# Gate and value products of 1,920 tokens by a seven-product block identity, output products as a stage of their own

## What was changed

The first 384 tokens stay as they are. The other 1,920 form two pairs of halves (512 and 512 tokens, 448 and 448). A unit is one pair by 256 hidden columns of the gate or of the value weights: there are 12 units a pair, gate and value in turn. In a unit both operands are cut into 2 by 2 blocks (inner dimension 256 + 256), and the four blocks of the result come from seven products of sums and differences of blocks instead of eight products. The weights are loaded again for each unit, added by VectorE, rounded by ScalarE, and their low parts made by GpSimd. The hidden rows go to DRAM; after the 24 units they are loaded tile by tile (128 tokens), split, and multiplied by the output weights in 15 tiles of 36 matmuls.

The sizes and the buffers (XS and XL share their place, XH is one buffer for both pairs):

```diff
+HALVES = (512, 512, 448, 448)
+HALF_AT = [CH + sum(HALVES[:h]) for h in range(len(HALVES) + 1)]
...
+SEVEN = 7
+UNITS_S = 2 * NSTRIP
+WBUFS = 3
+X_ORDER = 0, 1, 4, 3, 5, 6, 2
...
+    hT_rows = nc.dram_tensor("hT_rows", [TT, P, KF, P], F32, kind="Internal").ap()
...
+        XS, XL = [], []
+        for p_, at in ((0, x1_at), (1, wo_hi_at + 4 * KF * D)):
+            w = HALVES[2 * p_]
+            XS.append(Region(at).take(f"XS{p_}", SEVEN, KD // 2, w))
+            XL.append(Region(at).take(f"XL{p_}", SEVEN, KD // 2, w, dt=F32R))
+        XH = Region(gv_hi_at).take("XH", SEVEN, KD // 2, WIDE, dt=F32R)
```

SyncE, the loads of the gated rows:

```diff
+            def load_h(i):
+                if i < 2:
+                    sp.wait_ge(used_x[2], 2 * UNITS_S - 2 + i)
+                elif i < 5:
+                    sp.wait_ge(used_x[2], 2 * UNITS_S)
+                    if i == 3:
+                        sp.wait_ge(c12_ready, 2 * UNITS_S)
+                        sp.wait_ge(hst_out[0], 32 * UNITS_S // 2)
+                else:
+                    sp.wait_ge(y_done, i - 2)
+                for u in range(2):
+                    sp.wait_ge(hst_out[u], 32 * (NSTRIP // 2) * (1 if SECOND + i < HALF_AT[2] // P else 2))
+                b = h_buf(i)
+                sp.dma_start(HR[b][:], hT_rows[SECOND + i]).then_inc(ht_in[b], 16)
```

GpSimd, the low parts, and its order of work:

```diff
+            def subtract_w(n):
+                b = n % WBUFS
+                firsts, _, last = raw_blocks(n % 2)
+                pool.wait_ge(w_hi_ready, 3 * n + 2)
+                g.tensor_tensor(WL[b][:, 0:2], firsts, WH[b][:, 0:2].bitcast(F32), ALU.subtract).then_inc(w_lo_ready, 1)
+                g.tensor_tensor(WL[b][:, 6], last, WH[b][:, 6].bitcast(F32), ALU.subtract).then_inc(w_lo_ready, 1)
+                pool.wait_ge(w_hi_ready, 3 * n + 3)
+                g.tensor_tensor(cols_of(WL[b], slice(2, 6)), cols_of(WS[b], slice(2, 6)), cols_of(WH[b], slice(2, 6)).bitcast(F32),
+                                ALU.subtract).then_inc(w_lo_ready, 1)
...
+            def subtract_x(p_, s):
+                wait_for_low(pool, p_, s)
+                g.tensor_tensor(XL[p_][:, s], XS[p_][:, s], high_of(p_, s).bitcast(F32), ALU.subtract).then_inc(x_lo_pool, 1)
...
+            def subtract_h(i):
+                b = h_buf(i)
+                pool.wait_ge(ht_hi, i + 1)
+                g.tensor_tensor(*(t[b][:].rearrange("p k c -> p (k c)") for t in (HL, HR)),
+                                HH[b][:].rearrange("p k c -> p (k c)").bitcast(F32), ALU.subtract).then_inc(ht_lo, 1)
...
+            subtract_w(0)
+            subtract_w(1)
+            for s in X_ORDER:
+                if s not in DVE_LOWS:
+                    subtract_x(0, s)
+            def unit(n):
+                if n + 2 < 2 * UNITS_S:
+                    subtract_w(n + 2)
+                if n in (2, 5):
+                    fold(2 + n // 5)
+                if n == UNITS_S - 2:
+                    for made, a, b in ((3, 5, 0), (4, 2, 3)):
+                        difference(1, made, a, b)
+                if n == UNITS_S - 1:
+                    for made, a, b in ((6, 1, 4), (5, 2, 5)):
+                        difference(1, made, a, b)
+                    for s in (0, 1, 5):
+                        subtract_x(1, s)
+                if n == UNITS_S:
+                    for s in (6, 2):
+                        subtract_x(1, s)
+                if n in (UNITS_S + 3, UNITS_S + 5, UNITS_S + 7):
+                    subtract_wo_again((n - UNITS_S - 3) // 2)
+            for n in range(2 * UNITS_S):
+                unit(n)
```

ScalarE, the high parts and the copies, and its order of work:

```diff
+            def round_x(p_, s):
+                act.wait_ge(xn_done, 8 * p_ + (4 if s < 2 else 8))
+                if s in T_MAKES:
+                    act.wait_ge(t_step, 4 * p_ + T_MAKES[s])
+                if p_ == 0:
+                    act.wait_ge(v_ready, done(2 * (s // 2) + 2))
+                else:
+                    act.wait_ge(used_x[s], UNITS_S)
+                nc.scalar.activation(high_of(p_, s), XS[p_][:, s], ACT.Copy).then_inc(x_hi_ready, 1)
...
+            def round_w(n):
+                b = n % WBUFS
+                firsts, _, last = raw_blocks(n % 2)
+                act.wait_ge(raw_in[n % 2], 16 * (n // 2) + 16)
+                if n >= WBUFS:
+                    act.wait_ge(used_x[2], n - WBUFS + 1)
+                else:
+                    act.wait_ge(v_ready, done((4, 8, KF)[n]))
+                nc.scalar.activation(WH[b][:, 0:2], firsts, ACT.Copy).then_inc(w_hi_ready, 1)
+                nc.scalar.activation(WH[b][:, 6], last, ACT.Copy).then_inc(w_hi_ready, 1)
+                act.wait_ge(w_added, 4 * n + 4)
+                nc.scalar.activation(cols_of(WH[b], slice(2, 6)), cols_of(WS[b], slice(2, 6)), ACT.Copy).then_inc(w_hi_ready, 1)
...
+            def copy_p1(n):
+                w = width_of(n)
+                act.wait_ge(used_x[0], n + 1)
+                if n >= 1:
+                    act.wait_ge(c11_ready, n)
+                nc.scalar.activation(p1c[:, 0:w], ps[:, A_BANK + n % 2, 0:w], ACT.Copy).then_inc(p1c_ready, 1)
...
+            def copy_u2(n):
+                w = width_of(n)
+                act.wait_ge(used_x[4], n + 1)
+                if n >= 2:
+                    act.wait_ge(c12_ready, n - 1)
+                nc.scalar.activation(u2c(n), ps[:, A_BANK + n % 2, 0:w], ACT.Copy).then_inc(u2c_ready, 1)
...
+            def copy_p5(n):
+                w = width_of(n)
+                act.wait_ge(used_x[3], n + 1)
+                if n >= 1:
+                    act.wait_ge(a_used, n)
+                nc.scalar.activation(c22[:, 0:w], ps[:, C_BANK + n % 2, 0:w], ACT.Copy).then_inc(p5c_ready, 1)
...
+            def round_h(i):
+                b = h_buf(i)
+                act.wait_ge(ht_in[b], 16 * ((i - 2) // 3 if i >= 2 else 0) + 16)
+                nc.scalar.activation(HH[b][:].rearrange("p k c -> p (k c)"), HR[b][:].rearrange("p k c -> p (k c)"),
+                                     ACT.Copy).then_inc(ht_hi, 1)
...
+            def unit(n):
+                copy_p1(n)
+                if n == 0:
+                    copy_y()
+                if n % 2 == 1:
+                    sigmoids(n - 1, (0, 1, 2))
+                copy_u2(n)
+                if n % 2 == 1:
+                    sigmoids(n - 1, (3,))
+                copy_p5(n)
+                if n + 2 < 2 * UNITS_S:
+                    round_w(n + 2)
+                if n == 2:
+                    squares(2)
+                if n == 4:
+                    root(2)
+                    squares(3)
+                if n == 7:
+                    root(3)
+                if n == UNITS_S - 1:
+                    for s in X_ORDER[0:5]:
+                        round_x(1, s)
+                if n == UNITS_S:
+                    for s in X_ORDER[5:]:
+                        round_x(1, s)
+            for n in range(2 * UNITS_S):
+                unit(n)
+            round_h(0)
+            round_h(1)
```

TensorE, the seven products, the output products, and their order:

```diff
+            def product(n, s, bank, start=False):
+                p_, w, b = n // UNITS_S, width_of(n), n % WBUFS
+                if n % UNITS_S == 0:
+                    pe.wait_ge(*low_count(p_, s))
+                for k in range(KD // 2):
+                    last = three(ps[:, bank, 0:w], (WH[b][:, s, k, :], WL[b][:, s, k, :]), (XH[:, s, k, 0:w], XL[p_][:, s, k, :]),
+                                 start and k == 0, k == KD // 2 - 1, not start)
+                last.then_inc(used_x[s], 1)
...
+            def firsts(n):
+                pe.wait_ge(w_lo_ready, 3 * n + 3)
+                if n < 2:
+                    pe.wait_ge(silu_ready, done(KF - 1 + n))
+                    pe.wait_ge(lo_ready, done(KF - 1 + n))
+                else:
+                    pe.wait_ge(a_used, n - 1)
+                product(n, 0, A_BANK + n % 2, True)
+                product(n, 1, B_BANK + n % 2, True)
...
+            def c21(n):
+                pe.wait_ge(c22_ready, n + 1)
+                product(n, 6, A_BANK + n % 2)
...
+            def c12(n):
+                pe.wait_ge(p5c_ready, n + 1)
+                product(n, 2, C_BANK + n % 2)
...
+            def rest(n):
+                pe.wait_ge(p1c_ready, n + 1)
+                product(n, 4, A_BANK + n % 2)
+                if n > 0:
+                    c12(n - 1)
+                if n < 2:
+                    pe.wait_ge(ysb_ready, done(n + 1))
+                else:
+                    pe.wait_ge(c_used, n - 1)
+                product(n, 3, C_BANK + n % 2, True)
+                pe.wait_ge(u2c_ready, n + 1)
+                product(n, 5, A_BANK + n % 2)
...
+            def later_rows(i, at={}):
+                b, bank = h_buf(i), later_bank(i)
+                if i == 0:
+                    pe.wait_ge(wo_low_ready, WO_PIECES)
+                    pe.wait_ge(a_used, 2 * UNITS_S - 1)
+                elif i == 1:
+                    pe.wait_ge(c_used, 2 * UNITS_S)
+                elif i < 4:
+                    pe.wait_ge(c_used, 2 * UNITS_S - 1)
+                else:
```

(211 more changed lines are left out.)

624 lines of the change are left out of this document (358 added, 266 removed).

## What the kernel has to compute

```python
rms = np.sqrt(np.mean(x * x, axis=-1, keepdims=True) + 1e-06)
xn = x / rms * rms_g
g = xn @ w_gate                            # [2304, 512] @ [512, 1536]
silu = g * (1.0 / (1.0 + np.exp(-g)))
val = xn @ w_val                           # the same shapes
return (silu * val @ w_out).astype(np.float32)   # [2304, 1536] @ [1536, 512]
```

## The kernel as it stood

| | |
|---|---|
| median of 3 runs | 808.36 us (807.14 to 810.7) |
| the profiled execution | 807.56 us, span 805.7 us |
| granted TensorE clock, mean | 0.998 |
| TensorE busy | 791.6 us (98%) |
| VectorE, ScalarE, GpSimd busy | 477.9, 297.7, 228.4 us |
| TensorE's share of the chain that ended last | 89% |
| TensorE busy from 225 to 490 us (265 us) | 265 us |
| TensorE busy from 490 to 570 us (80 us) | 76.91 us |
| a load of 1,024 KB, issue to landing | 7.1 us (xraw), 7.6 us (raw_out) |

### One profiled run, no edit

How to read it: one execution, slowest core, us unless ns; L and a number is a source line. 1 busy time by engine, 2 the same in 40 slices (tenths; PEclk the granted TensorE clock), 3 DMA queues, 4 the chain that set the end, 5 groups by cost and what they waited for, 6 DMA issues and landing times.

```text
span 805.7 us, 13861 instructions
## 1 busy us (share of the span) xinstructions
PE 791.6 (98%) x4500; PEld 680.4 (84%) x4501; DVE 477.9 (59%) x931; ACT 297.7 (37%) x640; POOL 228.4 (28%) x234
## 2 busy tenths in 40 slices
PE   9999999999999999999999999999999999999996
PEld 8989999888888888888888898888888888888885
DVE  7889646746655487645766478826226536464351
ACT  7989733121131211312122212435334534543431
POOL 5585999026000260004300000052920110110100
PEclk9999999999999999999999999999999999999999
DMA  7998870020000300002000030335353643755100
GB/s 214 306 308 291 316 277 1 0 92 1 1 0 1 105 0 1 1 0 92 1 1 0 1 123 34 111 99 204 134 182 132 250 155 131 259 195 192 55 15 26
DMA packets 42169, 86.80 MB, mean 108 GB/s; under 512 B 6462, under 2 KB 14910, under 8 KB 41600
## 3 DMA queue, kind: packets, MB, share of 16 engines
q1 hardware_dynamic: 35600, 75.41, 27.1%
q0 software_dynamic: 3360, 10.40, 3.8%
q10 hardware_dynamic: 3152, 0.26, 0.3%
HBM read 72.54 MB, written 14.30 MB: 108 GB/s over the span
## 4 chain that ended last, share of the span: by engine, by line
PE 89%; DVE 6%; issue 2%; DMA 2%; ACT 1%; SPq 0%; DVEq 0%; ACTq 0%; POOLq 0%
PE ps L1195 26%; PE ps L1197 26%; PE ps L1196 26%; PE ps L1128 3%; DVE ps L1628 2%; PE ps L1349 2%; PE ps L1163 2%; PE ps L1148 1%; DMA kt<-kT 1%; PE ps L1267 1%; PE ps L1122 1%; DVE ps L1599 1%; ACT h_hi L927 1%; ACT pr L867 1%; DVE ssq L1500 0%
## 5 line engine op out<-in xcount | busy, mean ns | idle before, releaser
L1195 PE MATMUL ps<-xn_hi,GV_hi 128*128 128x512 f32 (+1 forms) x384 | 144.8, 377 | 0.0
L1197 PE MATMUL ps<-xn_hi,GV_lo 128*128 128x512 f32 (+1 forms) x384 | 144.4, 376 | 0.0
L1196 PE MATMUL ps<-xn_lo,GV_hi 128*128 128x512 f32 (+1 forms) x384 | 144.3, 376 | 0.0
L1628 DVE CUSTOM_DVE_ANT_0 ps<-ysb,wrb 128x512 f32<-128x512 f32 x120 | 88.8, 740 | 15.4 <-ACT ysb L932 1.6
L927 ACT ACTIVATE h_hi<-ps 128x512 fp32r<-128x512 f32 (+1 forms) x60 | 33.3, 555 | 170.8 <-DVE ps L1599 170.8
L921 ACT ACTIVATE sig<-ps 128x512 f32<-128x512 f32 (+1 forms) x60 | 33.3, 555 | 158.7 <-PE ps L1197 134.2
L1195 PE MATMUL ps<-Wo_hi,h_hi 128*128 128x512 f32 x216 | 84.4, 391 | 2.1 <-DVE h_lo L1601 2.1
L1197 PE MATMUL ps<-Wo_hi,h_lo 128*128 128x512 f32 x216 | 84.5, 391 | 0.0
L1196 PE MATMUL ps<-Wo_lo,h_hi 128*128 128x512 f32 x216 | 84.5, 391 | 0.0
L1196 PEld LDWEIGHTS ps<-xn_lo,GV_hi 128*128 128x128 f32 x384 | 72.1, 188 | 11.7
L1195 PEld LDWEIGHTS ps<-xn_hi,GV_hi 128*128 128x128 f32 x384 | 72.1, 188 | 11.5
(11 more groups left out here) (193 smaller groups left out, 1527.4 us busy)
## 6 DMA issues: line engine op xcount, KB each, us to landing
EW_raw<-w SPq DMA_DIRECT2D x32, 1024.0 KB, 7.4
vt<-vW SPq DMA_DIRECT2D x16, 512.0 KB, 5.2
kt<-kT SPq DMA_DIRECT2D x47, 96.0 KB, 4.6
qraw<-qT SPq DMA_DIRECT2D x15, 288.0 KB, 4.3
xT_rows<-xo SPq DMA_DIRECT2D x12, 288.0 KB, 3.4
raw_out<-w_out SPq DMA_DIRECT2D x3, 1024.0 KB, 7.6
xraw<-xT_rows SPq DMA_DIRECT2D x3, 1024.0 KB, 7.1
y_rows<-ysb SPq DMA_DIRECT2D x3, 1024.0 KB, 5.0
```

The source lines that it names most:

```text
L1195: nc.tensor.matmul(out, a_hi, b_hi, start=start, stop=False)
L1196: nc.tensor.matmul(out, a_hi, b_lo, start=False, stop=False)
L1197: return nc.tensor.matmul(out, a_lo, b_hi, start=False, stop=stop)
L1628: v.tensor_tensor_reduce(out=ps[:, MISC, :], in0=ysb[c][:, t, :], in1=wrb[:, e, :], scale=1.0, scalar=0.0, op0=ALU.mult, op1=ALU.add, accu ...
```

## Measured

Change in run time: +18.2%.

The changed kernel takes 955.41 us (953.1 to 956.8, 4 runs) against 807.92 us (807.14 to 810.7, 4 runs): a ratio of 1.1816, 95% interval 1.1792 to 1.184. It is 147 us slower.

A forecast was written before the change was run, and what follows sets the result against it. TensorE was taken to bound the stage, issuing matmuls without a gap. Against 30.5 us saved stood 33 us of new waits (15 + 5 + 8 + 3 + 2); forecast 810 us, range 794 to 825.

The forecast's parts named there:

- 30.5 us of matmuls saved: Gate and value products of 1,920 tokens: seven products instead of eight take 135 matmuls of 512 columns off TensorE's path.
- 33 us of new waits: Waits TensorE did not have before, over the whole kernel: 15 + 5 + 8 + 3 + 2 us.
- the term for VectorE in the units: Units 5 to 11: VectorE has 7.5 us of work in 9.5, plus 14 us of norms and reciprocals; 3 us late.
- the start of the second pair of halves: Unit 12: starts 10 us late behind GpSimd's in-order work; slots 6 and 2 cost about 5 us more.
- the first output tile: Output stage: it waits for its rounding and low part behind ScalarE's last copy, 4 to 5 us.
- The third tile: Output stage: it waits for a load issued only when the last hidden rows are done, 3 to 4 us.
- the first unit: Start of the units: waits behind three differences and two low parts of VectorE, 5 us.
- the first 384 tokens: First chunk, ahead of the units: 2 us added because its engines get more work.

## Review

### Why the prediction was wrong

**The main cause.** I forecast 810 us (794 to 825), break-even: 30.5 us of matmuls saved, 33 us of new waits. Measured: 955.4 us. What I had not priced is that VectorE and GpSimd stop each other. A VectorE instruction whose two inputs both lie in SBUF stands still while a GpSimd tensor instruction runs: the products for the router took 692 to 703 ns where none ran beside them (79 of 120), and up to 4,898 ns beside one. The change has VectorE add weights, multiply hidden rows and make router products from SBUF, and at the same time takes GpSimd from 228 to 426 us of busy time. With the router products' rows read from PSUM, and TensorE waiting for them before it takes the bank again, the kernel took 924.65 us; with GpSimd's low parts of the weights cut to 8 columns from the fourth unit on 904.46 us; with both 863.85 us. So 92 of the 147 us went with these two edits, the clock lost behind the waits included. The second one also took GpSimd's own time away; of that some 5 us shows (TensorE's waits for the low parts of the tokens, XL, fell from 26.5 to 21.6 us). The Trainium skill says it on the page "SBUF — State Buffer": a VectorE instruction with two SBUF inputs contends with a GpSimd instruction that reads SBUF ("Who interferes with whom"), and the second to issue is blocked until the first ends ("Summary: rules for kernel authors"). The trace agrees: 4.90 us beside a 4.61 us subtraction, and 0.70 us in all 96 cases with one input in PSUM, 54 of which ran beside a subtraction. It held the other way too: with the router products reading PSUM the median of GpSimd's subtraction for a tile of hidden rows fell from 3.87 to 3.48 us.

**The step that failed** is the term for VectorE in the units: 7.5 us of work in the 9.5 us that TensorE takes for a unit (256 hidden columns of a pair of halves), and from it only 3 us late, in units 5 to 11. That price holds for instructions that run alone. VectorE's own instructions of a unit (sums of weights, sums of products, the hidden rows) took 8.8 us on average in the change, and 7.1 with GpSimd's work on the weights short; the whole difference lies in those with two SBUF inputs, while those with one in PSUM took the same (0.60 to 0.70 us). With norms and routing VectorE was busy 10.2 us a unit (245.1 us over 24 units). TensorE's waits for c22, one of VectorE's sums for a unit, came to 42.9 us, in 19 places and not only in units 5 to 11. With GpSimd's work on the weights short they came to 9.9 us.

**No term at all for the output tiles.** The forecast has no wait of TensorE for VectorE's router products there. Alone they fit: eight of 0.70 us, 5.6 us in a tile of 8.1 (36 matmuls, 0.226 us apart). But GpSimd needs 3.5 us a tile for the low part of the hidden rows, and as each keeps the other out, the two have to be added: 9.1 us, more than 8.1. TensorE stood 34.7 us for VectorE's choice of experts, and 4.9 us when the products read PSUM.

**The warning was in the trace of before.** Its router products had a median of 701 ns, a mean of 740 and a longest of 1,120:

```profile
L1628 DVE CUSTOM_DVE_ANT_0 ps<-ysb,wrb x120: 689/701/1120, 175.2 to 501.0; 128x512 f32<-128x512 f32 x120
```

The 84 that ran beside no GpSimd tensor instruction took 689 to 702 ns, so the tail was the same standstill; the kernel before met it only with short GpSimd instructions (up to 256 columns, means of 0.5 to 1.0 us).

**What was right.** The matmul count fell as worked out (1,008 in place of 1,152). The waits in GpSimd's order were named and sized well: 18.6 us at the start of the second pair of halves (13.45 and 5.11) against 15 forecast; 4.8 us at the first output tile against 4 to 5. The third tile did not wait (3 to 4 forecast).

**What was too small.** At the first unit TensorE waited 2.8 and 5.1 us for low parts, and 1.8 ahead of it for the last hidden rows, against 5. For the first 384 tokens I added 2 us; their last slice began at 166.0 us and not 153.8, 12 us later. The slice in which TensorE waited 3.0 us for its hidden rows, at 115 us, took 13.4 in place of 6.3 us: ScalarE had waited 5.7 us for the load of the other tokens before it came to this slice's sigmoid. In the same stretch VectorE's first four sums of weights took 11.3 us beside GpSimd's subtractions, where they take 1.7 alone. And I missed one order: GpSimd's first low part of the expert weights stood ahead of the ninth tile's rows and had to wait for a rounding that came only at the end of the eighth: 11.4 us. With this order mended (and the order at the second pair of halves too) on top of both edits, the wait went, but the kernel took 860.5 us where it had taken 863.9, since VectorE's routing was then the next to be late: there steps of 0.19 us with two SBUF inputs took up to 4.54 us beside GpSimd's subtractions.

**The clock.** I had none in the sum. Most long waits cost more than themselves. The timeline of TensorE after a wait of 3.98 us:

```profile
330.68 0.79 PE L1543 MATMUL ps<-XH,WH 128*128 128x512 f32 x1 [3.98 <-DVE c L1963]
...
335.54 0.63 PE L1545 MATMUL ps<-XH,WL 128*128 128x512 f32 x1
335.96 0.63 PE L1543 MATMUL ps<-XH,WH 128*128 128x512 f32 x1
...
338.08 0.40 PE L1545 MATMUL ps<-XH,WL 128*128 128x512 f32 x1
338.31 0.39 PE L1543 MATMUL ps<-XH,WH 128*128 128x512 f32 x1
```

The matmuls start 0.43 us apart and then 0.23: about 1.2 GHz and then 2.4. In the units and tiles 131 matmuls can be counted at the slow pace, 25 us more than at the fast one. The granted clock was 0.90 in the units and 0.85 in the output tiles, and with both edits 0.95 and 0.93 (router products from PSUM, weights' low parts short).

**What stays open.** With both edits the kernel is still 56 us over the one before, so without the matmuls saved 86.5 us of cost are left. The profile of that run accounts for them: TensorE idle 76.2 us against 14.1 (62 more), and busy 785.8 us against the 761.1 that the matmuls left would have taken at before's pace (24.7 more). How much of this would go if GpSimd's remaining work (sums of squares, differences, low parts of rows) did not meet VectorE's either was not separated. Nor was what the seven products gain by themselves: no run has the change without any of these waits.

### What to carry to other kernels

Before work is moved to VectorE or GpSimd, list which VectorE instructions have both inputs in SBUF; their time and GpSimd's tensor time in the same stretch have to be added up, not laid side by side, and the sum set against the time of the engine that bounds the stage. An operand that is in PSUM anyway should be read there: here that took 31 us off. A mean well over the median in a group of equal instructions is the sign to look for; whether the long ones ran beside the other engine's instructions then settles it.

### What the runs showed of the hardware

A VectorE product of 512 columns with one input in PSUM took 698 to 700 ns in all 96 cases, 54 of them beside GpSimd subtractions of 3.5 and 4.6 us; with both inputs in SBUF it took 692 to 703 ns beside none and up to 4,898 ns beside one. Small VectorE instructions stand still too: a step of 32 columns, 0.19 us alone, took 4.54 us.

Cutting GpSimd's instructions into 256 columns does not give strict turns: one router product of 2.69 us stood behind three pieces in a row. The two engines' busy time together hardly changed (1,074 us, and 1,091 with the pieces), and the kernel gained 13 us of 147 only.

TensorE's pace halved behind waits from 2.1 us (at 458 us) to 22.1 us, though not behind each: behind one of 3.5 us (at 256 us) it stayed. After 3.98 us of waiting the matmuls ran 0.43 us apart from 330.7 to 336.4 us before they were back at 0.23.
